# Windowed attention in 18 steps of four 32-query blocks instead of 24 steps of 96 queries, ahead of two expert layers

## What was changed

The queries are taken in blocks of 32 with 64 keys each, the 32 before the block and its own. A step takes four neighbouring blocks, 128 queries, and there are 18 steps, so that a step may span two batches. A score tile is 32 queries by 64 keys, one matmul for each block and head; the four blocks of a step lie under one another on the 128 partitions. Probabilities of two heads stand side by side, so one transpose of 128 by 128 turns two heads of four blocks, and there are four of them in a step. The value matmul is one for each block and head too, with 64 keys and 32 queries. q and k are read as 48 rows of 12 tokens (3 KB) for each head, a pair of heads at a time, and are turned by matmuls with the identity, 48 tokens of one head each; the copy out of PSUM puts the columns in token order. The turned q and k of a whole batch stand in SBUF, for two batches at once. The values of a batch are read once, and the 32 keys before each block are copied from SBUF to SBUF.

```diff
-TQ = 96
-TK = TQ + WINDOW
-NT = S // TQ
+QB = WINDOW
+KEYS = QB + WINDOW
+NBK = P // QB
+TPB = S // QB
+STEPS = B * TPB // NBK
 RES = S // DILATION
+ORDER = (0, 2, 1, 3)
+HALF = TPB // 2
+U, ROWS = 48, S // 48
 PAIRS = H // 2
+NH = H // 2
 DC = DM // P
-STEPS = B * NT
...
+        V_BYTES = 4 * 2 * 2 * TPB * D
+        KT_BYTES, QT_BYTES, RAW_BYTES = 4 * (WINDOW + S), 4 * S, 4 * 2 * ROWS * D
+        val = [at(second_half[0], "val0", [P, 2, 2, TPB, D])]
+        raw_tail = at(second_half[0] + V_BYTES, "raw_tail", [P, 2, ROWS * D])
+        prob_at = second_half[0] + V_BYTES + RAW_BYTES
+        prob = at(prob_at, "prob", [P, 3, PAIRS, 2, KEYS])
+        raw_prob = at(prob_at, "raw_prob", [P, 2, ROWS * D])
+        stats = prob_at + 4 * 3 * H * KEYS
+        assert RAW_BYTES <= 4 * 3 * H * KEYS and stats + 4 * 7 * H <= second_half[0] + 4 * WE
+        kT_all = at(second_half[1], "kT1", [P, PAIRS, WINDOW + S])
+        val.append(at(second_half[1] + PAIRS * KT_BYTES, "val1", [P, 2, 2, TPB, D]))
+        kt_tail = second_half[1] + PAIRS * KT_BYTES + V_BYTES
+        assert kt_tail + KT_BYTES <= second_half[1] + 4 * WE and 2 * KT_BYTES <= 4 * TB * DM and KT_BYTES <= 8 * TT
+        kT = [[at(o, f"kT0{n}", [P, WINDOW + S]) for n, o in enumerate((kt_tail, y_at, y_at + KT_BYTES, gate_at))],
+              [kT_all[:, n, :] for n in range(PAIRS)]]
+        raw_hi, raw_lo = (at(first_half[n], f"raw_in{n}_half", [P, DC, F1]) for n in range(2))
+        assert S <= F1 // 2 and ROWS * D <= F1 // 2
+        qT = [[xT[:, n, (B - 1) * S:B * S] for n in range(PAIRS)],
+              [raw_lo[:, n, F1 // 2:F1 // 2 + S] for n in range(PAIRS)]]
+        raws = [raw_hi[:, 0:2, F1 // 2:F1 // 2 + ROWS * D], raw_hi[:, 2:4, F1 // 2:F1 // 2 + ROWS * D],
+                raw_tail[:], raw_prob[:]]
+        RING = 3
+        probT = [at(table_at, "probT0", [P, PAIRS, P]), at(rowhot_at, "probT1", [P, PAIRS, P])]
...
+        psO = ps[:, 4:6, 0:2 * P]
+        psT = ps[:, 4, :]
+        def psS(s):
+            return ps[:, 2 * (s % 2):2 * (s % 2) + 2, 0:SB]
+        SUB = (range(0, 8), range(8, ROWS))
+        def psQK(g, sub):
+            first = 6 if g >= PAIRS else 6 - 2 * sub if g % 2 == 0 else 2 * sub
+            return [ps[:, first + n, 0:len(SUB[sub]) * U] for n in range(2)]
...
+        AHEAD = 3
+        FAR_LOADS = 12
+        def slot_of(g):
+            return RING if g == PAIRS - 1 else g if g < PAIRS else (g - PAIRS) % RING
+        def qk_uses(g):
+            return 32 * sum(slot_of(n) == slot_of(g) for n in range(g + 1))
+        def pair_at(s):
+            return PAIRS + s if s < PAIRS else s + PAIRS - 1 if PAIRS < s < B * PAIRS - 3 else None
+        def load_raw(eng, g, src, p0):
+            b, n = divmod(g, PAIRS)
+            eng.dma_start(raws[slot_of(g)][p0:p0 + U], src[b, 2 * n:2 * n + 2].rearrange("h (u i) d -> u h (i d)", i=ROWS)
+                          ).then_inc(qk_loaded[slot_of(g)], 16)
+        def split_tokens(g, sub, to, bank):
+            n0, n = SUB[sub][0], len(SUB[sub])
+            if g % PAIRS < PAIRS // 2:
+                return (to.rearrange("p (u i) -> p i u", i=ROWS)[:, n0:n0 + n, :],
+                        bank.rearrange("p (i u) -> p i u", u=U))
+            return (to.rearrange("p (q u j) -> p j q u", q=DILATION, u=U)[:, n0 // DILATION:(n0 + n) // DILATION],
+                    bank.rearrange("p (j q u) -> p j q u", q=DILATION, u=U))
+        def place_of(kind, t):
+            return t if kind == 0 else 2 * (t % HALF) + t // HALF
+        W_STEPS = (2, 3, 5, 6, 8, 9, 11, 12)
+        X_STEP = STEPS - DC
...
-            def transpose_qk(s):
-                pe.wait_ge(qk_loaded[s % RING], qk_uses(s))
-                if s == 0:
+            def turn_qk(g, sub):
+                before = 2 * g + sub if g >= PAIRS else 2 * (g - 2) + sub + 1 if g >= 2 else 0
+                if before:
+                    pe.wait_ge(q_evac, before)
+                    pe.wait_ge(k_evac, before)
+                if sub == 0:
+                    pe.wait_ge(qk_loaded[slot_of(g)], qk_uses(g))
+                if g == 0:
                     pe.wait_ge(ident_in, 16)
-                elif s <= AHEAD:
-                    pe.wait_ge(q_evac, s)
-                else:
-                    pe.wait_ge(pt_evac, s - AHEAD)
-                for pair in range(PAIRS):
-                    x = nc.tensor.transpose(psT[:, 0, pair * TQ:(pair + 1) * TQ],
-                                            q_raw[s % RING][:, 2 * pair:2 * pair + 2, :], ident[0:TQ, 0:TQ])
+                psq, psk = psQK(g, sub)
+                for to, i in enumerate(SUB[sub]):
+                    if g % PAIRS >= PAIRS // 2:
+                        to = to // DILATION * DILATION + ORDER.index(i % DILATION)
+                    cols, src = slice(to * U, (to + 1) * U), slice(i * D, (i + 1) * D)
+                    for h in range(2):
+                        rows = slice(h * D, (h + 1) * D)
+                        x = nc.tensor.matmul(psq[rows, cols], raws[slot_of(g)][0:U, h, src], ident[0:U, 0:U],
+                                             start=True, stop=True)
+                        y = nc.tensor.matmul(psk[rows, cols], raws[slot_of(g)][64:64 + U, h, src],
+                                             ident[64:64 + U, 64:64 + U], start=True, stop=True)
                 x.then_inc(qt_done, 1)
-                if s >= 1:
-                    pe.wait_ge(k_evac, s)
-                for pair in range(PAIRS):
-                    x = nc.tensor.transpose(psT[:, 2, pair * TQ:(pair + 1) * TQ],
-                                            k_raw[s % RING][:, 2 * pair:2 * pair + 2, :], ident[0:TQ, 0:TQ])
-                x.then_inc(kt_done, 1)
+                y.then_inc(kt_done, 1)
             def scores(s):
-                t = s % NT
-                pe.wait_ge(q_evac, s + 1)
-                pe.wait_ge(k_evac, s + 1)
+                blocks = blocks_of(s)
+                ready = 2 * PAIRS * (blocks[-1][0] + 1)
+                pe.wait_ge(q_evac, ready)
+                pe.wait_ge(k_evac, ready)
                 if s == 0:
                     pe.wait_ge(cast, 2)
-                    pe.wait_ge(zeroed, 1)
+                    pe.wait_ge(zeroed, ZEROED)
                 if s >= 2:
                     pe.wait_ge(exp_done, s - 1)
                 for e in range(2):
-                    for g, kind in enumerate((int(t == 0), (1, 2, 0)[t % 3])):
-                        nc.tensor.matmul(psS[0:TQ, s % 2, e, g * 2 * TK:(g + 1) * 2 * TK], identb[0:TQ, 0:TQ],
-                                         mask[:, kind, :], start=(g == 0), stop=False, skip_group_check=True)
+                    for kind in range(2):
+                        nc.tensor.matmul(psS(s)[:, e, kind * 2 * KEYS:(kind + 1) * 2 * KEYS], identb[:],
+                                         mask[:, MASK_OF[s][kind], :].unsqueeze(1).to_broadcast([P, 2, KEYS]),
+                                         start=(kind == 0), stop=False, skip_group_check=True)
                 for pair in range(PAIRS):
-                    for e in range(2):
-                        x = nc.tensor.matmul(psS[0:TQ, s % 2, e, pair * TK:(pair + 1) * TK],
-                                             qT[e * D:(e + 1) * D, pair, t * TQ:(t + 1) * TQ],
-                                             kT[e * D:(e + 1) * D, pair, t * TQ:t * TQ + TK],
-                                             start=False, stop=(pair == PAIRS - 1), skip_group_check=True)
+                    for a, (b, t) in enumerate(blocks):
+                        for e in range(2):
+                            x = nc.tensor.matmul(psS(s)[a * QB:(a + 1) * QB, e, pair * KEYS:(pair + 1) * KEYS],
+                                                 qT[b % 2][pair][e * D:(e + 1) * D, t * QB:(t + 1) * QB],
+                                                 kT[b % 2][pair][e * D:(e + 1) * D, t * QB:t * QB + KEYS],
+                                                 start=False, stop=(pair == PAIRS - 1), skip_group_check=True)
                 x.then_inc(s_done, 1)
             def transpose_prob(s):
                 pe.wait_ge(norm_done, s + 1)
-                if s >= 1:
-                    pe.wait_ge(pt_evac, s)
-                for h in (4, 5, 6, 7, 0, 1, 2, 3):
-                    if h == 0 and s + AHEAD < STEPS:
-                        pe.wait_ge(q_evac, s + AHEAD + 1)
-                    x = nc.tensor.transpose(psT[:, h // 4, (h % 4) * TQ:(h % 4 + 1) * TQ],
-                                            prob[:, s % 3, h, :], ident[0:TQ, 0:TQ])
+                if s >= 2:
+                    pe.wait_ge(o_evac, s - 1)
+                for n in range(PAIRS):
+                    x = nc.tensor.transpose(psT[:, n * P:(n + 1) * P], prob[:, s % 3, n], ident[:])
                 x.then_inc(pt_done, 1)
             def weigh_values(s):
-                b, t = divmod(s, NT)
-                pe.wait_ge(pt_evac, s + 1)
-                g, u = t % GROUPS, t // GROUPS
```

(159 more changed lines are left out.)

236 lines of the change are left out of this document (126 added, 110 removed).

## The program it belongs to

```python
B, H, S, D = 4, 8, 576, 64
scores = q @ k.T / sqrt(D)
rel = pos[:, None] - pos[None, :]
mask_plain = (rel >= 0) & (rel < 32)                      # heads 0 to 3
mask_dil = (rel >= 0) & (rel < 128) & (rel % 4 == 0)      # heads 4 to 7
attn = softmax(where(mask, scores, -1e9))
x = (attn @ v) as rows of 512, one for each of 2304 tokens
x = (h * cos(h)) @ w_out, h = x @ w_in                    # 512 -> 2048 -> 512
out = sum over the top two experts of weight * relu(x @ w1[e]) @ w2[e]
```

## Baseline

| what | value |
|---|---|
| median of three runs | 1012.01 us |
| span of the profiled execution | 1007.8 us |
| TensorE busy over the span | 992.0 us (98%) |
| VectorE, ScalarE, GpSimd busy | 575.2, 445.8, 354.9 us |
| matmul records in the span | 6176 |
| chain that ended last, TensorE's share | 39% of the span |
| bytes moved by DMA | 99.60 MB, mean 99 GB/s |

### Profiler output for the unedited kernel

The page is one execution under the profiler, slowest core; times in us unless marked ns, Lnnn a source line. Parts: engine busy times, 40 slices in busy tenths (PEclk is TensorE's granted clock), DMA queues, the critical chain, the costliest instruction groups (busy, mean ns, idle before and its releaser), DMA issues. The chain is left out here.

```text
span 1007.8 us, 17738 instructions
## 1 busy us (share of the span) xinstructions
PE 992.0 (98%) x6176; PEld 877.2 (87%) x6176; DVE 575.2 (57%) x1189; ACT 445.8 (44%) x1091; POOL 354.9 (35%) x349
## 2 busy tenths in 40 slices
PE   7999999999999999999999999999999999999998
PEld 5878898888889889889888888999898989999896
DVE  4888766576576576576676754434344444424322
ACT  5989665453454544534547333333132323323111
POOL 2656786222222222222231355143241425133241
PEclk9999999999999999999999999999999999999999
DMA  9787356000000000005006154434353533434130
GB/s 203 178 177 170 74 138 227 33 2 1 31 1 31 0 1 31 1 0 186 14 12 231 55 187 137 144 108 143 130 176 113 177 130 109 142 125 154 41 110 30
DMA packets 101252, 99.60 MB, mean 99 GB/s; under 512 B 72707, under 2 KB 73187, under 8 KB 101184
## 3 DMA queue, kind: packets, MB, share of 16 engines
q1 hardware_dynamic: 86352, 66.38, 22.2%
q0 software_dynamic: 10000, 31.15, 10.0%
q10 hardware_dynamic: 4832, 1.18, 0.7%
HBM read 80.61 MB, written 20.07 MB: 100 GB/s over the span
## 5 line engine op out<-in xcount | busy, mean ns | idle before, releaser
L1807 POOL TENSOR_TENSOR g_lo<-gate,g_hi 128x384 fp32r<-128x384 f32 x95 | 98.0, 1031 | 278.3 <-ACT g_hi L1099 278.3
L1159 ACT ACTIVATE uh_hi<-ps 128x306 fp32r<-128x306 f32 (+1 forms) x112 | 47.8, 426 | 274.1 <-PE ps L155 270.3
L154 PE MATMUL ps<-ux_lo,w_hi 128*128 128x306 f32 (+1 forms) x448 | 136.5, 305 | 0.0
L155 PE MATMUL ps<-ux_hi,w_hi 128*128 128x306 f32 (+1 forms) x448 | 136.0, 304 | 0.0
L153 PE MATMUL ps<-ux_hi,w_lo 128*128 128x306 f32 (+1 forms) x448 | 135.8, 303 | 0.1
L153 PE MATMUL ps<-x_hi,w_lo 128*128 128x384 f32 x384 | 133.6, 348 | 0.1
L1543 DVE SCALAR_TENSOR_TENSOR uh_lo<-ps,uh_hi 128x306 fp32r<-128x306 f32 (+1 forms) x112 | 53.3, 476 | 136.3 <-ACT uh_hi L1159 127.8
L155 PE MATMUL ps<-x_hi,w_hi 128*128 128x384 f32 x384 | 129.3, 337 | 0.0
L154 PE MATMUL ps<-x_lo,w_hi 128*128 128x384 f32 x384 | 129.2, 337 | 0.0
L153 PE MATMUL ps<-w_hi,g_lo 128*128 128x512 f32 x288 | 114.0, 396 | 0.5 <-DVE g_lo L1504 0.5
L155 PE MATMUL ps<-w_hi,g_hi 128*128 128x512 f32 x288 | 114.0, 396 | 0.0
(11 more groups left out here) (230 smaller groups left out, 2033.3 us busy)
## 6 DMA issues: line engine op xcount, KB each, us to landing
xT<-in_w SPq DMA_DIRECT2D x32, 1024.0 KB, 9.2
out<-table SPq DMA_DIRECT2D x18, 256.0 KB, 3.9
y_rows<-y_sb SPq DMA_DIRECT2D x6, 768.0 KB, 3.5
y_sb<-in_w_out SPq DMA_DIRECT2D x16, 256.0 KB, 3.4
q_raw<-in_q SPq DMA_DIRECT2D x40, 96.0 KB, 3.2
k_raw<-in_k SPq DMA_DIRECT2D x30, 96.0 KB, 2.8
w_raw<-in_w_in SPq DMA_DIRECT2D x4, 512.0 KB, 5.0
v_near<-in_v SPq DMA_DIRECT2D x8, 256.0 KB, 3.7
```

What stands on the lines that cost most here:

```text
L154: nc.tensor.matmul(psum, s_hi, m_lo, start=False, stop=False)
L155: return nc.tensor.matmul(psum, s_hi, m_hi, start=False, stop=stop)
L1159: nc.scalar.activation(u_h[0][:, f, piece_at[piece]], psH[:, f % 2, 0:PIECE[piece]], ACT.Relu).then_inc(u_hhi, 1)
L1807: nc.gpsimd.tensor_tensor(g2[1][:, f % 2, :], gate[:, f % 2, :], g2[0][:, f % 2, :], ALU.subtract).then_inc(glo_done, 1)
```

## Measured

Change in run time: +6.3%.

The changed kernel takes 1075.68 us (median of four runs, 1074.04 to 1076.77) against 1011.82 us, a ratio of 1.063 with a 95% interval of 1.060 to 1.065. The side was forecast; the size was not: 64 us in place of 26, and outside the range.

What follows compares the result with a forecast made beforehand. TensorE was taken to set the pace through its number of small matmuls: 134 us against 94, 40 us more, less 12 us taken back, moving the last value matmuls from near 117.1 to near 145 us. Forecast 1038 us, range 1000 to 1062.

Steps and rivals of the forecast that it cites:

- The side: Whole kernel: slower by over 0.3% had chance 0.73, within 0.3% 0.06, faster by over 0.3% 0.21.
- That TensorE pays by the number of its records, and that it sets the pace: Roughly the first 116 us: TensorE, busy 24.78 of 25 us between 75 and 100, pays for its number of small matmuls.
- The cost of a record: TensorE in the changed kernel: about 38 ns per score record, 30 per turning record, about 25 per value record.
- the turns' 46 us and the values' 29 us: TensorE in the changed kernel: 1536 turning records take 46 us, 1152 value records 29 us.
- the slope beside them: TensorE's record cost: 32 columns fewer save about 18 ns, and some 10 ns stay with every record.
- The line: TensorE's record cost by columns, from records of 66 ns at 128 columns and 48 ns at 96, carried to smaller records.
- strongest way to a faster kernel: TensorE: tiles in different quarters run side by side, 15 to 20 ns a record, kernel near 995 us; faster overall 0.21.
- I take back 12 us for fewer waits between engines: Attention: 18 steps for 24, fewer waits, shorter tail, fewer longer rows to load, halved exp columns give back 12 us.
- The sum: TensorE's attention work: about 134 us after the change, 94 us before, so 40 us more.
- the 40 us of dearer records: TensorE in attention: 40 us more work by the summed costs of its matmul records.
- The range: Whole kernel: 1000 to 1062 us around a forecast of 1038 us.

## Looking back

### Why the time went up by 64 us, and why the prediction had 26

**The main cause.** TensorE stops for want of instructions. Every 127 matmuls and weight loads or so the next 16 KB of its program must have come; in the changed kernel 31 such pieces are needed before attention ends, in the old one ten. The idle time that no wait explains is 31.9 us against none, half of the 65.4 us by which attention ends later. That the stops belong to the program's pieces is shown: all eighteen end 1.2 to 1.8 us after a piece has landed, a second execution had its stops at the same matmuls with 31.7 us in all, and with each turn of two heads made by one transpose, at a quarter of the records, they fell to 6.6 us. That they are longer under traffic is shown as well: with the later q and k not loaded, at the same records, they were 10.1 and 13.8 us, and the kernel took 1054.7 us, 21 us less. That they have a floor of their own, some 3.4 to 3.7 us for a piece, is read from the distances between pieces and wasn't tried by itself.

**The rest of the idle time.** TensorE waits 8.7 us for VectorE's copies against 0.3, because turned probabilities and value products share a bank, and 3.5 us more for data. With one transpose for two heads and no later q and k loaded, the stops were 5.9 us and the kernel took 1026.8 us. The 17 us that were left are stops, copies and loads: TensorE was busy for 7.6 us less than in the old kernel and idle for 23 us more.

**The half clock** is the second cause as far as the rows go, and no run tried it by itself. TensorE is busy 21.6 us longer in the changed kernel, and it was at half clock for about 135 us of attention, against 12 us in the old kernel. The profile lists the clock from 115.8 us on only; before that the records' rate shows it: 64 value records take 1.83 us at 78 us, as at 127 us where the listed clock is 0.50, and 1.06 us at 147 us where it is 1.00. From start to start, idle time taken out, turns, values and scores took 46, 28 and 21 us; at the full-clock rates of 15, 17 and 15 ns a record it would be 23, 19 and 17. That is some 35 us for the clock in these three, an estimate, and more than the whole 21.6 us. How much of it the kernel would get back at full clock is open, for faster records run into more stops. The stops themselves may bring the half clock about: it fell at 122.7 us, where a stop of 4.4 us ended, and at 139.7 us, behind one of 2.5 us. That is read and wasn't tried.

**That TensorE pays by the number of its records, and that it sets the pace**: half right. It set the pace of the old kernel, but in the changed one it is busy for 20.3 of the 25 us from 75 to 100, and the other engines less than half.

**The cost of a record**, 38 ns for scores, 30 for turns, 25 for values, together 119 us: measured 95 us. At full clock all three are too high, with 15, 15 and 17 ns. At half clock a score record took 17 ns, a turn 26 and a value record 29. So the turns' 46 us and the values' 29 us came out almost to the microsecond by luck: rates read from full-clock rows met records at half clock. The figures also don't follow from the slope beside them: 18 ns less for each 32 columns, from 66 ns at 128 columns, gives 30, 21 and 12 ns; the three figures fit 10 ns and about 14 ns for each 32 columns. The line was drawn through tiles that use half the array or all of it and carried to tiles of a quarter and less. The argument that such tiles run beside one another, which the prediction named as its strongest way to a faster kernel, was right about the cost: with the scores of the old kernel cut into tiles of 32 by 64, three times the records, the kernel took 1011.8 us against 1010.2, and the 48 scores of a step took 0.68 us where 16 had taken 1.05. It was wrong about the time. For tiles that keep all rows the line was too low: with values cut to 32 queries over 128 rows and turns cut to one head, the old kernel took 1034.8 us, a value record costing 29 ns at full clock. The Trainium skill, "TensorE: Matmul & The Clock Gate", under "Wait — 56ns, not 53.3ns?", has matmuls start no closer than about 25 ns however small; the 15 to 17 ns measured here, with neighbouring matmuls in different quarters of the array, are below it, and the measurement decides.

**"I take back 12 us for fewer waits between engines"**: this is the step that failed. It went the wrong way by more than the whole forecast: the idle time of TensorE rose by 43.8 us, 31.9 of them stops for instructions. The busy time, forecast to rise by 40 us, rose by 21.6. The sum counted what a record costs once it is there and left out what it costs to bring it, and it had no term for the clock. The rows could have warned of the first: the page before lists a queue of instructions with 41 packets, and tripling the matmuls of a stretch triples its share of them. So the side was right and the reason was not: the 40 us of dearer records didn't come as forecast, and the stops, which nobody counted, did.

**The range**: its upper end, 1062 us, allowed for dearer records, and for no cost of another kind.

### What to carry to other kernels

Count TensorE's instructions as traffic: in straight-line code each 127 matmuls with their weight loads need another 16 KB of program, and a stretch that gets through them in less than about 4 us (an estimate from pieces no closer than 3.4 us), or during heavy loads, stops in places where the program waits for nothing. Small tiles of different quarters are cheap by themselves, so cut them only where the pace leaves room, and prefer a load layout that lets one transpose turn two heads. When a timeline shows "issue" idle time within one group of equal matmuls, look for an even number of records between the stops before looking for a missing buffer. And look where the profile's list of clocks begins: ahead of it a printed 1.00 is no measurement, and a group of equal records, timed early and late, tells which clock it was.

### What the runs showed of the hardware that was not expected

At full clock, score matmuls of 32 queries by 64 keys start 15 ns apart, with 32 stationary columns at 64 rows; value records of 64 rows and 32 columns 17 ns apart; value records of 128 rows and 32 columns 29 ns apart. The half clock costs them unequally: 64 value records took 1.83 us in place of 1.06, 64 score records 1.11 in place of 0.96. A piece of program took 0.9 to 1.7 us to move, and TensorE went on 1.2 to 1.8 us after it, in every stop of every run. The changed kernel was at half clock for 135 and 140 us in two executions, in different places, with spans 0.6 us apart; where a stretch is held by its program, slower records may fill time that would have been idle. The last part is argued.
